# Splitting the activations of a batch's first token tile in two goes

### What is the reference?

```python
def _moe_ref(x, w_gate, w_val, w_out):          # x 1536x512, w_gate and w_val 512x1536, w_out 1536x512
    g = x @ w_gate
    silu = g * (1.0 / (1.0 + np.exp(-g)))
    val = x @ w_val
    return (silu * val @ w_out).astype(np.float32)
```

### What was edited?

The split of token tile 0 of each batch (tiles 0 and `TPB`, 6) is made in two parts: feature tiles 0 to 10, and feature tile 11. `A_PARTS` lists all parts in order, and `a_split` and `a_high` count parts. The first part waits for the gated steps of feature tiles below 11 alone, and stands one step earlier in the program of ScalarE and VectorE; the second stands a step later. The projection waits for the second part only ahead of its twelfth feature tile. In the first batch `high_w(FT)` on ScalarE, the rounding of the next batch's first gate and value weights, moves behind the last `tanh`.

```diff
@@ -390,10 +390,19 @@
 
             return ps[:, GATE_B[(2 * s + part) % 3], 0:CH]
 
-        def tile_steps(t):
+
+
+        A_PARTS = [(t, lo, hi) for t in range(NT)
+                   for lo, hi in (((0, FT - 1), (FT - 1, FT)) if t % TPB == 0 else ((0, FT),))]
+
+        def a_parts(t, f=FT - 1):
+
+            return 1 + max(i for i, (t2, lo, hi) in enumerate(A_PARTS) if t2 < t or t2 == t and lo <= f)
+
+        def tile_steps(t, hi):
 
             b, c = t // TPB, t % TPB // TPC
-            return 1 + max(s for s in range(STEPS) if SEQ[s][0] // FT == b and SEQ[s][1] == c)
+            return 1 + max(s for s in range(STEPS) if SEQ[s][0] // FT == b and SEQ[s][0] % FT < hi and SEQ[s][1] == c)
 
         def tokens(t):
             return slice(t % TPB * P, (t % TPB + 1) * P)
@@ -855,12 +864,13 @@
 
             def project(t, after=()):
 
-                pe.wait_ge(a_split, t + 1)
                 if t == 0:
                     pe.wait_ge(s_masked, 2 * UNITS)
                 need(pe, x2_out, t - 1)
                 o = ps[:, X2_B[t % 2], :]
                 for f in range(FT):
+                    if (t, f) in [(t2, lo) for t2, lo, _ in A_PARTS]:
+                        pe.wait_ge(a_split, a_parts(t, f))
                     if t == 0:
                         pe.wait_ge(wo_split[f % 2], f // 2 + 1)
                     pe.matmul(o, ah[t % 2][:, f, :], woh[:, f, :], start=(f == 0), stop=False)
@@ -1208,15 +1218,17 @@
                 need(act, u_done, s - 1)
                 act.activation(th[:, s % 2, :], place_of(s, 0), ACT.Tanh, scale=0.5).then_inc(tanh_done, 1)
 
-            def high_a(t):
-                act.wait_ge(a_done, tile_steps(t))
+            def high_a(t, part=0):
+                n = a_parts(t, 0) + part
+                _, lo, hi = A_PARTS[n - 1]
+                act.wait_ge(a_done, tile_steps(t, hi))
                 need(act, out_done, t - 1)
                 if t == 0:
                     act.wait_ge(norm_done, UNITS)
                 if t == 1:
                     for r in range(2):
                         act.wait_ge(wo_split[r], FT // 2)
-                act.activation(ah[t % 2][:, :, :], acts[:, :, tokens(t)], ACT.Copy).then_inc(a_high, 1)
+                act.activation(ah[t % 2][:, lo:hi, :], acts[:, lo:hi, tokens(t)], ACT.Copy).then_inc(a_high, 1)
 
             def copy_x2(t):
                 act.wait_ge(rt_filled, t + 1)
@@ -1234,7 +1246,7 @@
                 if m == 0:
                     act.wait_ge(gv_done, 2 * STEPS)
                 if m == PIECES1:
-                    act.wait_ge(a_split, NT)
+                    act.wait_ge(a_split, len(A_PARTS))
                 act.wait_ge(st_in[m % STAGES], 16 * (m // STAGES + 1))
                 act.activation(expert(False, 0, m), staged[:, m % STAGES, :], ACT.Copy).then_inc(e_high, 1)
 
@@ -1305,12 +1317,14 @@
             high_wo(6, 7)
             tanh(s + 4)
             high_wo(8, 9)
+            high_a(0)
             tanh(s + 5)
-            high_w(FT)
             high_wo(10, 11)
+            high_a(0, 1)
             tanh(s + 6)
             assert s + 6 == SPB - 1
-            for t in range(TPB):
+            high_w(FT)
+            for t in range(1, TPB):
                 high_a(t)
                 if t == 1:
                     high_w(FT + 1)
@@ -1324,7 +1338,11 @@
                     exponents(0, *ROUTES[0])
                 if i % CPB == 1 and FT + i // CPB + 2 < B * FT:
                     high_w(FT + i // CPB + 2)
-            high_a(TPB)
+                if i == SPB - 3:
+                    high_a(TPB)
+                if i == SPB - 2:
+                    high_a(TPB, 1)
+
             high_a(TPB + 1)
             for m in range(PIECES1):
                 high_expert(m)
@@ -1477,13 +1495,15 @@
                 dve.wait_ge(gv_done, 2 * s + 2)
                 dve.wait_ge(u_done, s + 1)
                 if s == SPB:
-                    dve.wait_ge(a_split, TPB)
+                    dve.wait_ge(a_split, a_parts(TPB - 1))
                 dve.scalar_tensor_tensor(out=acts[:, n % FT, c * CH:(c + 1) * CH], in0=u[:, :], scalar=0.5,
                                          in1=place_of(s, 1), op0=ALU.mult, op1=ALU.mult).then_inc(a_done, 1)
 
-            def low_a(t):
-                dve.wait_ge(a_high, t + 1)
-                dve.tensor_tensor(al[t % 2][:, :, :], acts[:, :, tokens(t)], ah[t % 2][:, :, :].bitcast(F32),
+            def low_a(t, part=0):
+                n = a_parts(t, 0) + part
+                _, lo, hi = A_PARTS[n - 1]
+                dve.wait_ge(a_high, n)
+                dve.tensor_tensor(al[t % 2][:, lo:hi, :], acts[:, lo:hi, tokens(t)], ah[t % 2][:, lo:hi, :].bitcast(F32),
                                   ALU.subtract).then_inc(a_split, 1)
 
             def low_wo(m):
@@ -1624,14 +1644,15 @@
             gated(s)
             normalise(UNITS - 1)
             for i in range(1, 7):
+                if i == 5:
+                    low_a(0)
                 gate(s + i)
-                if i == 6:
-                    low_a(0)
                 gated(s + i)
                 if i < 6:
                     low_wo(2 * i - 1)
-                    if i == 5:
-                        low_wo(2 * i + 1)
+                if i == 5:
+                    low_a(0, 1)
+                    low_wo(2 * i + 1)
             low_a(1)
             for t in range(TPB):
                 copy_x2(t)
@@ -1641,8 +1662,12 @@
 
             for i in range(SPB):
                 s = SPB + i
+                if i == SPB - 2:
+                    low_a(TPB)
                 gate(s)
                 gated(s)
+                if i == SPB - 2:
+                    low_a(TPB, 1)
                 if i == TPB - 1:
                     dve.wait_ge(r_built, R_CONSTS)
                     choose(0)
@@ -1653,7 +1678,6 @@
                     scales(0, *ROUTES[0])
                 if i == TPB + 2:
                     places(0)
-            low_a(TPB)
             low_a(TPB + 1)
             for t in range(TPB, NT - 1):
                 copy_x2(t)
```

### What did one profiled run look like?

How to read it: one execution, slowest core, us unless ns; L and a number is a source line. 1 busy time by engine, 2 the same in 40 slices (tenths; PEclk the granted TensorE clock), 3 DMA queues, 4 the chain that set the end, 5 groups by cost and what they waited for, 6 DMA issues and landing times.

```text
span 601.1 us, 10149 instructions
## 1 busy us (share of the span) xinstructions
PE 576.8 (96%) x3722; PEld 504.5 (84%) x3723; DVE 222.2 (37%) x430; ACT 213.7 (36%) x397; POOL 203.7 (34%) x175
## 2 busy tenths in 40 slices
PE   7999999999998999999999989998899999999994
PEld 7577888889997888999999978887788888888883
DVE  3496535555447232124622233237591014600000
ACT  5376433445445010132222233131044344343341
POOL 4426251223565200031332214000265445654552
PEclk9999999999999999999999999998999999999998
DMA  9999942211533100012122032300564114211110
GB/s 212 166 216 223 200 101 54 55 37 36 176 115 96 53 35 36 19 35 71 42 65 70 1 135 99 100 35 19 191 206 147 46 42 140 86 36 52 37 53 20
DMA packets 86714, 53.44 MB, mean 89 GB/s; under 512 B 46479, under 2 KB 77199, under 8 KB 86672
## 3 DMA queue, kind: packets, MB, share of 16 engines
q1 hardware_dynamic: 84352, 45.52, 29.3%
q0 software_dynamic: 2320, 7.34, 3.8%
HBM read 46.56 MB, written 6.55 MB: 88 GB/s over the span
## 4 chain that ended last, share of the span: by engine, by line
PE 90%; DVE 4%; issue 2%; DMA 1%; SPq 1%; ACT 1%; POOL 0%; POOLq 0%; DVEq 0%; ACTq 0%
PE ps L851 12%; PE ps L853 11%; PE ps L852 11%; PE ps L1058 8%; PE ps L1060 8%; PE ps L1059 8%; PE ps L866 6%; PE ps L868 6%; PE ps L867 6%; PE ps L755 2%; PE ps L802 2%; PE ps L828 2%; PE ps L1081 2%; PE ps L894 2%; PE ps L763 2%
## 5 line engine op out<-in xcount | busy, mean ns | idle before, releaser
L851 PE MATMUL ps<-xTh,wh 128*128 128x384 f32 x384 | 132.9, 346 | 0.0
L853 PE MATMUL ps<-xTh,wl 128*128 128x384 f32 x384 | 128.8, 335 | 0.0
L852 PE MATMUL ps<-xTl,wh 128*128 128x384 f32 x384 | 128.5, 335 | 0.0
L642 POOL TENSOR_TENSOR wl<-wraw,wh 128x1024 fp32r<-128x1024 f32 x24 | 59.3, 2470 | 186.3 <-ACT wh L1196 186.3
L851 PEld LDWEIGHTS ps<-xTh,wh 128*128 128x128 f32 x384 | 72.1, 188 | 2.5 <-issue 2.0
L852 PEld LDWEIGHTS ps<-xTl,wh 128*128 128x128 f32 x384 | 72.2, 188 | 0.0
L853 PEld LDWEIGHTS ps<-xTh,wl 128*128 128x128 f32 x384 | 72.1, 188 | 0.0
L1209 ACT ACTIVATE th<-ps 128x384 f32<-128x384 f32 x48 | 23.6, 492 | 120.2 <-PE ps L853 120.2
L866 PE MATMUL ps<-woh,ah 128*128 128x512 f32 x144 | 58.1, 403 | 5.0 <-DVE al L1486 2.7
L1472 DVE SCALAR_TENSOR_TENSOR u<-th,ps 128x384 f32<-128x384 f32 x48 | 26.6, 554 | 83.7 <-ACT th L1209 83.7
L868 PE MATMUL ps<-woh,al 128*128 128x512 f32 x144 | 56.7, 394 | 0.0
(11 more groups left out here) (194 smaller groups left out, 907.2 us busy)
## 6 DMA issues: line engine op xcount, KB each, us to landing
staged<-in_moe_w SPq DMA_DIRECT2D x24, 512.0 KB, 4.1
wraw<-in_moe_w_gate SPq DMA_DIRECT2D x24, 256.0 KB, 3.1
wraw<-in_moe_w_val SPq DMA_DIRECT2D x24, 256.0 KB, 3.4
vw<-in_v SPq DMA_DIRECT2D x20, 192.0 KB, 5.1
kraw<-in_k SPq DMA_DIRECT2D x12, 256.0 KB, 4.8
qraw<-in_q SPq DMA_DIRECT2D x12, 256.0 KB, 5.2
vraw<-in_v SPq DMA_DIRECT2D x6, 512.0 KB, 6.5
woraw<-in_moe_w_out SPq DMA_DIRECT2D x12, 256.0 KB, 4.6
```

The costliest lines, as they stand in the source:

```text
L642: pool.tensor_tensor(wl[:, r, :, :], wraw[:, r, :, :], wh[:, r, :, :].bitcast(F32), ALU.subtract)\
L851: pe.matmul(o, wh[:, n % 2, part, col], xTh[b][:, t, tok], start=(t == 0), stop=False)
L852: pe.matmul(o, wh[:, n % 2, part, col], xTl[b][:, t, tok], start=False, stop=False)
L853: mm = pe.matmul(o, wl[:, n % 2, part, col], xTh[b][:, t, tok], start=False, stop=(t == KT - 1))
```

### How long did it take before?

| what | value |
|---|---|
| time, median of 3 runs | 602.87 us (602.76 to 603.14) |
| the profiled execution's own time | 602.97 us |
| its span in the trace | 601.1 us |
| TensorE busy (matmul) | 576.8 us, 96% |
| VectorE, ScalarE, GpSimd busy | 37%, 36%, 34% |
| mean granted TensorE clock | 0.991 |
| share of TensorE in the chain that ended last | 90% |

### What happened to the run time?

Faster: a run takes 0.88% less time than it did.

The changed kernel took 597.72 us (median of 6 runs, 595.45 to 598.96) against 603.38 us before (median of 6, 602.76 to 604.49). The ratio is 0.9912, 95% interval 0.9892 to 0.9931: by this ratio 5.3 us faster, between 4.2 and 6.5. The profiled execution took 597.54 us, with a span of 595.7 us and a mean granted clock of 0.988 (before 602.97, 601.1 and 0.991).

The account below looks back on a forecast made before the run. The prediction took the kernel to be bound by TensorE, busy for 96% of the span. Its terms, 2.67 + 1.5 + 1.7 = 5.9 us, gave 597.0 us, range 596.2 to 598.7 us.

Parts of the forecast that it names:

- three gains: At both batches' ends: 2.67 us of first-batch idleness, 1.5 us of low clock behind it, 1.7 us of second-batch idleness.
- The first batch's idle time goes wholly, 2.67 us.: Between the first batch's last gated-MLP matmul and first projection matmul: TensorE's whole 2.67 us of idleness goes.
- The low clock behind the stop was caused by the stop, 1.5 us.: Behind the first batch's stop: granted clock of 0.50, then 0.57, taken as caused by the stop; 1.5 us gained.
- The second batch saves 1.7 us, as the wait for the last gating stays.: Ahead of the second batch's projection: idleness of 2.36 us shrinks to about 0.65 us, still awaiting all gated activations.
- No clock to win in the second batch.: Behind the second batch's stop: no gain from the clock, only 1.7 us of idleness saved.
- Everything behind passes the gain on.: Behind the changed places: all is TensorE's chain and passes on the gain, 5.9 us in sum.

Follow-up runs that it names:

- a third trace: Kernel before with ten unused identity matmuls in the first batch's stop, nothing of the split; 603.25 us against 602.84 us, ratio 0.9999.

### Why was the prediction right, and what its sum left out?

The forecast was 597.0 us with a range of 596.2 to 598.7 us, as a sum of three gains that make 5.9 us; 597.72 us was measured, a gain of 5.3 us (4.2 to 6.5). The main cause of the gain is that TensorE no longer stands still for the subtraction of a batch's first token tile, and, in the first batch, no longer runs at the low clock after having stood still. Call the way from the start of a batch's last MLP matmul to the start of its first projection matmul the seam. In the trace the first seam fell from 3.01 to 0.17 us, the six projections behind it from 50.96 to 49.34, and the second seam from 2.70 to 0.99 us: 6.17 us together. From the first scores to the last projection the gain was 6.15 us, and 6.15 us again in a second pair of traces.

- *The first batch's idle time goes wholly, 2.67 us.* It did: the projection starts 0.17 us after the last MLP matmul, 2.84 us earlier. The last part of the split was ready at 187.72 us; about 189 us was expected on the time axis of the trace before, which is 187.7 us with the 1.28 us by which the changed kernel's trace was ahead from its start. The split is what closes the seam: with only the rounding of the next batch's weights moved, as the change also does, VectorE's two subtractions for `wol` took 1.29 us and not 4.14, but the seam shrank by no more than 1.00 us, and the other 1.84 us need the split. The split without that move was not run, so how much of the 1.00 us it would have brought by itself stays open. The Trainium skill, in "SBUF — State Buffer", section "SBUF: two separate sides", tells that VectorE and GpSimd share a pair of ports, and that of a VectorE operation with two SBUF inputs and a GpSimd operation that reads SBUF the one that starts first holds the pair for its whole instruction while the other stands. The trace of the kernel before agrees: GpSimd's two subtractions started first each time (187.60 and 188.85 us, against 188.11 and 189.36) and ended at 188.89 and 191.70 us, and VectorE's two ended 0.55 us behind them, at 189.44 and 192.25 us.
- *The low clock behind the stop was caused by the stop, 1.5 us.* Right, and shown: with ten matmuls of the identity put into the stop of the kernel before, the projection started as late as before, the granted clock stayed at 1.00 (2.4 GHz) and not at 0.50 (1.2 GHz), and the six projections took 49.47 us instead of 50.96, so the clock's share is 1.49 us. Three traces had this stop with nothing in it, and all had the low clock behind it; five had it filled, shortened or gone, and none had. The changed kernel's projections took 1.62 us less; the 0.13 us over the clock's share was there at the full clock too, as 49.47 and 49.48 us behind the filled and the shortened stop against 49.34 and 49.35 us behind none. The Trainium skill, in "TensorE: Matmul & The Clock Gate", section "What's actually happening", calls the low clock the default that activity releases; this agrees with the filled stop, where the engine waited for its operand as long but was at work. The 1.5 us did not show in the time of the filled kernel, though, 603.25 us against 602.84: its trace lost 1.61 us at the second stop and 1.54 us in stretches that nothing had touched, and its other runs were not traced.
- *The second batch saves 1.7 us, as the wait for the last gating stays.* It measured 1.71 us, with 0.65 us of idleness left, which the profile puts down to that gating; with the second batch's split alone it was the same.
- *No clock to win in the second batch.* True of the two traces that were compared, but not in general. The untouched second stop, 2.70 to 2.75 us from matmul to matmul, had the clock at 1.00 in three traces, and about 0.5 behind it in two: with the first batch's split alone and with the first stop filled, where the projections then took 57.66 us instead of 56.05. So the closed second stop also takes away a risk of 1.6 us, which the sum left out.
- *Everything behind passes the gain on.* This step did not hold. From the last projection to the last matmul the changed kernel took 183.31 us in one trace and 182.34 us in another, against 181.31 and 181.29 us. The largest single piece is 1.04 us in routing, where 24 filler instructions (matmuls of the identity, whose results are not used) kept TensorE for 5.12 us and not 4.08 before it came to the slots. VectorE's operand for these was ready 3.1 us after the filler's start in both kernels, so both waited for the filler, the changed one longer: the granted clock over it was 0.50 and not 0.64. A faster start of the program, 15.21 us instead of 16.49 up to the first scores, gave 1.28 us back. Neither stretch is touched by the change. In both, the slower trace had TensorE at the pace of the low clock for longer: over the 20 us behind the last projection the mean granted clock was 0.74 in the changed kernel and 0.91 before, and at the start eight transposition passes took 1.97 us before and 1.09 us in the changed kernel. What sets that was not found.

So the mechanism was right at both seams, and the three terms together came 0.3 us larger than forecast. That the whole came 0.5 us below the forecast sum between the two traces, 5.43 us, is the net of two stretches that the forecast did not have, +1.28 and -2.00 us: the nearness of the forecast time to the measured one is in part luck.

The single parts were timed at 2 us (first batch alone, ratio 0.9968, 0.9944 to 0.9993) and 2.7 us (second alone, 0.9955, 0.9925 to 0.9986) by their ratios, against 5.3 us for the whole; the intervals are as wide as the differences between them, with the kernel before running from 600.83 to 607.90 us over 31 runs, so what each part gives is read from the stages of the traces and not from these times.

### What carries over to other kernels?

When a matmul stage waits for an elementwise pass over the whole output of the stage before, split that pass so that all but the last producer's piece is done while the last one still computes; what must remain behind the last step is then one small instruction. Count a stop of TensorE with what follows it: here stops of 2.4 to 2.7 us of idleness cost 1.5 to 1.6 us more where the low clock followed, and whether it did varied at one of two places. Compare two traces stage by stage, from the same matmul to the same matmul, as untouched stages here moved by 1 to 2 us and would have hidden or faked a part of the gain. And take a second trace before a stretch is called steady.

### What was unexpected of the hardware?

- The two stops behave unlike, though nearly equal. The first, 3.00 to 3.06 us from matmul to matmul, brought the low clock in three traces of three; the second, 2.70 to 2.75 us, in two of five. It did not come behind a stop of 2.01 us, seen once, nor behind the 0.99 us that the change leaves at the second seam, seen three times.
- Matmuls meant to keep the clock up can themselves become the wait. In routing, twenty-four filler instructions took 4.32 us at a mean granted clock of 0.64 and 5.47 us at 0.50, while VectorE's operand was ready 3.1 us after their start.
- At the start of the program, eight passes of the first transpositions took 1.97 us in the trace before and 1.09 us in the changed kernel's, with a granted clock recorded as 1.00 in both. In a third trace 1.97 us is what eight such passes took at a recorded 0.50, so the durations are to be believed there and not the record.
